# The prompt-packing work in other turns of a software-pipelined loop, and the router logits in another PSUM bank

### What is the reference?

```python
def sm_attn(qq, kk, vv):
    s = scale * np.matmul(qq, kk.transpose(0, 1, 3, 2))
    s = s - np.max(s, axis=-1, keepdims=True)
    a = np.exp(s)
    a = a / (np.sum(a, axis=-1, keepdims=True) + 1e-09)
    return np.matmul(a, vv)

p_packed = sm_attn(p, k, v)                 # batch 8, heads 8, 32 rows of 64 for each head
x = sm_attn(q, p_packed, p_packed)          # 576 queries a head -> x: 4608 tokens x 512
...
h = x @ w_in                                # 512 -> 1024
e = np.exp(h - h_max)
sm = e / (np.sum(e, axis=-1, keepdims=True) + 1e-09)
solu = h * sm
ln = (solu - mu) / np.sqrt(var + 1e-06) * g_ln
y = ln @ w_out                              # 1024 -> 512
...
logits = y @ w_gate                         # 8 experts, top 1
out[mask] = gate_w[mask, None] * (np.maximum(xe @ w1[e], 0.0) @ w2[e])
```

### What does the change do?

Units are made in the odd turns of a pair and multiplied in the even ones behind them, where before they were made in the even turns and multiplied in the odd ones: the last unit of a pair is now multiplied in turn 8 of 9, and there the scores of the next tile stand behind `up_hi`. The logits and their transpose move from bank 2 to bank 7, columns 256 to 511, and with them the wait for `pick`: it goes from `turn_z` (of tile t) to `turn_a` (of tile t + 1). In PE's list `m_half(v, 0)` moves behind the first six chunks of `down_hi` and the second half behind `turn_a`. In VectorE's list `m_lo(v, 0)` stands behind `solu` and `row_sum` and ahead of `pick`, and `pick` ahead of `a_lo`. In ScalarE's list `m_hi`, `squares` and `k_et` move. `m_hi` signals once for both of its instructions.

```diff
--- before.py
+++ after.py
@@ -45,8 +45,8 @@
 
 
 
-RK0 = 2 * P
-LT0, LG0 = 0, P
+LT0, LG0 = 2 * P, 3 * P
+RK0 = LT0
 
 ET0, KS0 = 2 * P, 512 - (S - 512)
 
@@ -197,7 +197,6 @@
         a_ps = ps[:, 7, 0:2 * P]
         x_ps = ps[:, 6, :]
         g_ps = ps[:, 7, :]
-        l_ps = ps[:, 2, :]
 
 
         constants_set, zeroed, small_weights_in, numbers_set, numbers_cast, blanks_set = map(
@@ -290,11 +289,12 @@
         def unit_at(t):
 
             i, m = t // TPP, t % TPP
-            return (i + 1) * HP + m // 2 if 0 <= t < LAST and m % 2 == 0 and m < 8 else None
+            return (i + 1) * HP + m // 2 if 0 <= t < LAST and m % 2 == 1 and m < 8 else None
 
         def m_at(t):
 
-            return unit_at(t - 1)
+            i, m = t // TPP, t % TPP
+            return (i + 1) * HP + m // 2 - 1 if 0 <= t < LAST and m % 2 == 0 and m > 0 else None
 
         def k_bank(u):
 
@@ -641,14 +641,15 @@
                 for s in range(2):
                     nc.scalar.activation(m_rows(u, 0, s, slice(0, F)),
                                          flat(m_bank(u), 0, F)[s * 64:(s + 1) * 64, :],
-                                         ACT.Copy).then_inc(m_hi_done, 2)
+                                         ACT.Copy).then_inc(m_hi_done, 1)
 
             def m_hi(u, h):
                 m_free(act, u)
                 act.wait_ge(m_product, 2 * u + h + 1)
                 for s in range(2):
-                    nc.scalar.activation(m_rows(u, 0, s, slice(h * 512, (h + 1) * 512)),
-                                         ps[s * 64:(s + 1) * 64, m_bank(u), :], ACT.Copy).then_inc(m_hi_done, 1)
+                    mm = nc.scalar.activation(m_rows(u, 0, s, slice(h * 512, (h + 1) * 512)),
+                                              ps[s * 64:(s + 1) * 64, m_bank(u), :], ACT.Copy)
+                mm.then_inc(m_hi_done, 1)
 
             for k in range(0, KF, 2):
                 out_t(k)
@@ -728,7 +729,7 @@
             def copy_lt(t):
                 act.wait_ge(logits_t_done, t + 1)
                 wait(act, logits_turned, t)
-                nc.scalar.activation(lt[:], l_ps[:, LT0:LT0 + P], ACT.Copy).then_inc(logits_copied, 1)
+                nc.scalar.activation(lt[:], g_ps[:, LT0:LT0 + P], ACT.Copy).then_inc(logits_copied, 1)
 
             def exp_l(t):
                 q = t % 2
@@ -761,23 +762,24 @@
                     exp_s(t + 1)
                 if there(t - 1):
                     z_raw(t - 1)
+                if there(t):
+                    exp_h(t)
+                if there(t - 1):
+                    copy_lt(t - 1)
+                if u is not None:
+                    k_exp(u)
                 if v is not None:
                     m_hi(v, 0)
+                if there(t):
+                    squares(t)
+                if u is not None:
+                    k_et(u)
+                if there(t + 1):
+                    a_hi(t + 1)
                 if there(t - 1):
-                    copy_lt(t - 1)
-                if there(t):
-                    exp_h(t)
-                if u is not None:
-                    k_exp(u)
-                    k_et(u)
+                    exp_l(t - 1)
                 if v is not None:
                     m_hi(v, 1)
-                if there(t + 1):
-                    a_hi(t + 1)
-                if there(t):
-                    squares(t)
-                if there(t - 1):
-                    exp_l(t - 1)
                 if LAST <= t < LAST + NCH:
                     first_hi(t - LAST)
                 if there(t - 1):
@@ -899,17 +901,17 @@
                                         ALU.subtract).then_inc(packed_lo, 1)
 
             def first_m_lo(u):
+                dve.wait_ge(m_hi_done, 2 * u + 2)
                 for s in range(2):
-                    dve.wait_ge(m_hi_done, 4 * u + 2 * s + 2)
                     nc.vector.tensor_tensor(m_rows(u, 1, s, slice(0, F)),
                                             flat(m_bank(u), 0, F)[s * 64:(s + 1) * 64, :],
                                             m_rows(u, 0, s, slice(0, F)).bitcast(F32),
                                             ALU.subtract).then_inc(m_lo_done, 1)
 
             def m_lo(u, h):
+                dve.wait_ge(m_hi_done, 2 * u + h + 1)
                 cols = slice(h * 512, (h + 1) * 512)
                 for s in range(2):
-                    dve.wait_ge(m_hi_done, 4 * u + 2 * h + s + 1)
                     mm = nc.vector.tensor_tensor(m_rows(u, 1, s, cols), ps[s * 64:(s + 1) * 64, m_bank(u), :],
                                                  m_rows(u, 0, s, cols).bitcast(F32), ALU.subtract)
                 mm.then_inc(m_lo_done, 1)
@@ -1020,7 +1022,7 @@
 
                 n = 4 * t
                 dve.wait_ge(logits_turned, t + 1)
-                nc.vector.tensor_reduce(lg[:], l_ps[:, LG0:LG0 + P].rearrange("p (k e) -> p e k", k=4)[:, 0:E, :],
+                nc.vector.tensor_reduce(lg[:], g_ps[:, LG0:LG0 + P].rearrange("p (k e) -> p e k", k=4)[:, 0:E, :],
                                         AX.X, ALU.add).then_inc(pick_chain, 1)
                 dve.wait_ge(pick_chain, n + 1)
                 nc.vector.tensor_reduce(tok[:, 1:2], lg[:], AX.X, ALU.max).then_inc(pick_chain, 1)
@@ -1057,24 +1059,25 @@
                     z_lo(t - 1)
                 if there(t):
                     max_h(t)
+                if there(t + 1):
+                    sum_s(t + 1)
                 if u is not None:
                     k_max(u)
-                if v is not None:
-                    m_lo(v, 0)
-                if there(t + 1):
-                    sum_s(t + 1)
                 if there(t):
                     solu(t)
                     row_sum(t)
+                if v is not None:
+                    m_lo(v, 0)
+                if u is not None:
+                    k_sum(u)
+                if there(t - 1):
+                    pick(t - 1)
                 if there(t + 1):
                     a_lo(t + 1)
-                if there(t - 1):
-                    pick(t - 1)
+                if u is not None:
+                    k_pp(u)
                 if v is not None:
                     m_lo(v, 1)
-                if u is not None:
-                    k_sum(u)
-                    k_pp(u)
 
             def e_x_lo(t):
                 dve.wait_ge(e_x_hi_done, t + 1)
@@ -1379,7 +1382,8 @@
                 pe.wait_ge(probs_done, t + 1)
                 if t == 0:
                     pe.wait_ge(m_lo_done, 2 * HP)
-                wait(pe, rank_read, t - 2)
+                if t >= 2:
+                    pe.wait_ge(pick_chain, 4 * (t - 2) + 1)
                 turn(a_ps, sbuf[:].rearrange("p a b -> p (a b)"), 2, probs_turned)
 
             def up_parts(t):
@@ -1436,8 +1440,6 @@
             def turn_z(t):
                 pe.wait_ge(solu_done, t + 1)
                 wait(pe, z_raw_done, t)
-                if t >= 1:
-                    pe.wait_ge(pick_chain, 4 * (t - 1) + 1)
                 if t == 0:
                     pe.wait_ge(packed_lo, HP)
                     pe.wait_ge(keys_kept, HP)
@@ -1445,17 +1447,18 @@
 
             def logits_t(t):
                 pe.wait_ge(z_raw_done, t + 1)
+                wait(pe, rank_read, t)
                 if t == 0:
                     pe.wait_ge(gates_chain, 6)
                 for k in range(KF):
                     g = 32 * (k % 4)
-                    mm = nc.tensor.matmul(l_ps[g:g + 32, LT0:LT0 + P], wog[:, k, :], zraw[:, k * P:(k + 1) * P],
+                    mm = nc.tensor.matmul(g_ps[g:g + 32, LT0:LT0 + P], wog[:, k, :], zraw[:, k * P:(k + 1) * P],
                                           start=(k < 4), stop=(k >= 4))
                 mm.then_inc(logits_t_done, 1)
 
             def turn_logits(t):
                 pe.wait_ge(logits_copied, t + 1)
-                nc.tensor.transpose(l_ps[:, LG0:LG0 + P], lt[:], ident[:]).then_inc(logits_turned, 1)
+                nc.tensor.transpose(g_ps[:, LG0:LG0 + P], lt[:], ident[:]).then_inc(logits_turned, 1)
 
             def rank(t):
 
@@ -1467,7 +1470,9 @@
 
             for t in range(-1, NT + 2):
                 u, v = unit_at(t), m_at(t)
-                if there(t + 1):
+
+                late = v is not None and (t + 1) % TPP == 0
+                if there(t + 1) and not late:
                     scores(t + 1)
                 if v is not None:
                     k_turn_pp(v)
@@ -1475,28 +1480,33 @@
                     rank(t - 2)
                 if there(t):
                     up_hi(t)
+                if late:
+                    scores(t + 1)
+                if there(t):
                     up_lo(t)
                 if u is not None:
                     k_scores(u, t)
+                if there(t - 1):
+                    down_hi(t - 1, range(0, 3))
+                    logits_t(t - 1)
+                    down_hi(t - 1, range(3, 6))
                 if v is not None:
                     m_half(v, 0)
                 if there(t - 1):
```

(20 more changed lines are left out.)

### Where does the old version spend its time?

One profiled execution on the slowest core, in us unless ns is written; L12 is line 12 of the kernel. 1 busy time (PEld: TensorE's weight loads), 2 busy tenths in 40 slices (PEclk: granted clock), 3 DMA queues, 4 the chain that ended last, 5 costly groups with the idle time before them and its releaser, 6 DMA issues.

```text
span 1080.2 us, 20090 instructions
## 1 busy us (share of the span) xinstructions
PE 1010.7 (94%) x5707; PEld 794.1 (74%) x5708; DVE 510.0 (47%) x1219; ACT 444.1 (41%) x767; POOL 287.2 (27%) x637
## 2 busy tenths in 40 slices
PE   7658999999999999999995999999999999999994
PEld 4436777777777777777774788888888888888883
DVE  3345656666666656676655342522252422244221
ACT  3345555555655655555651332421151421133120
POOL 1431222222222222255561121221122221122111
PEclk9659999999999999999997999999999999999998
DMA  9312222122232211521103641511151331111110
GB/s 354 93 33 69 89 84 83 40 89 79 89 98 88 86 37 37 177 67 41 40 31 108 242 148 49 194 39 49 39 194 46 121 115 48 39 39 39 49 39 29
DMA packets 64759, 92.62 MB, mean 86 GB/s; under 512 B 42944, under 2 KB 45120, under 8 KB 64704
## 3 DMA queue, kind: packets, MB, share of 16 engines
q1 hardware_dynamic: 55584, 61.96, 17.9%
q0 software_dynamic: 9120, 29.97, 8.1%
HBM read 70.37 MB, written 21.54 MB: 85 GB/s over the span
## 4 chain that ended last, share of the span: by engine, by line
PE 88%; ACT 3%; issue 3%; DVE 3%; DMA 1%; POOL 1%; SPq 0%; ACTq 0%; POOLq 0%; DVEq 0%
PE ps L1338 40%; PE ps L1424 13%; PE ps L1345 9%; PE ps L1403 7%; PE ps L1412 3%; PE ps L1431 3%; PE ps L1374 2%; PE ps L1303 2%; PE ps L1452 2%; PE ps L1260 2%; PE ps L1280 2%; PE ps L1269 1%; DVE aTr L988 1%; ACT aTr L697 1%; POOL w_in L440 1%
## 5 line engine op out<-in xcount | busy, mean ns | idle before, releaser
L1338 PE MATMUL ps<-W,xr 128*128 (+1 forms) x912 | 223.9, 401 | 2.4 <-DVE xr L1081 2.4
L1338 PE MATMUL ps<-W,zr 128*128 x912 | 222.2, 398 | 2.6 <-DVE zr L1154 2.6
L1338 PEld LDWEIGHTS ps<-W,xr 128*128 128x128 f32 x912 | 169.7, 189 | 41.6 <-DVE xr L1081 1.8
L1338 PEld LDWEIGHTS ps<-W,zr 128*128 128x128 f32 x912 | 168.3, 188 | 41.0 <-issue 2.8
L1424 PE MATMUL ps<-w_out,zr 128*128 128x512 f32 x576 | 149.7, 411 | 0.0
L1424 PEld LDWEIGHTS ps<-w_out,zr 128*128 128x128 f32 x576 | 103.8, 190 | 30.6 <-issue 7.3
L800 ACT ACTIVATE zr<-ps 128x1024 fp32r<-128x1024 f32 x38 | 39.0, 1026 | 196.5 <-PE ps L1345 196.5
L457 POOL TENSOR_TENSOR small<-half 128x1 f32<-128x1 f32 x77 | 21.6, 280 | 344.8 <-DVE yb L1166 195.5
L795 ACT ACTIVATE hbuf<-ps 128x1024 f32<-128x1024 f32 x38 | 38.9, 1024 | 137.1 <-PE ps L1338 137.1
L1081 DVE TENSOR_TENSOR xr<-ps,xr 128x512 fp32r<-128x512 f32 x39 | 26.9, 690 | 144.2 <-ACT xr L790 144.2
L1166 DVE TENSOR_SCALAR yb<-ps,gate 128x512 f32<-128x512 f32 x38 | 28.5, 751 | 137.8 <-PE ps L1338 137.8
(11 more groups left out here) (216 smaller groups left out, 1489.7 us busy)
## 6 DMA issues: line engine op xcount, KB each, us to landing
raw_e<-w_exp SPq DMA_DIRECT2D x48, 512.0 KB, 5.8
qb<-y_sorted POOLq DMA_DIRECT2D x40, 257.0 KB, 3.0
vb<-v_t SPq DMA_DIRECT2D x16, 640.0 KB, 5.5
kb<-k_t SPq DMA_DIRECT2D x16, 576.0 KB, 4.3
qb<-q_t SPq DMA_DIRECT2D x144, 64.0 KB, 3.0
y_sorted<-pad SPq DMA_DIRECT2D x8, 257.0 KB, 4.0
raw_out<-w_moe SPq DMA_DIRECT2D x4, 512.0 KB, 5.2
raw_in<-w_moe SPq DMA_DIRECT2D x4, 512.0 KB, 14.3
```

Of the source, the lines that this page charges most:

```text
L1338: mm = nc.tensor.matmul(dst, lhs[:, a, k * P:(k + 1) * P], rhs(b, cols), start=(first and n == 0), stop=(last and n == 2))
```

### What were the times without the change?

| | |
|---|---|
| time, median of 3 runs | 1081.75 us (1080.2 to 1084.9) |
| the profiled execution's own time | 1081.75 us |
| its span | 1080.2 us |
| PE busy | 1010.7 us (94%) |
| PE weight load busy | 794.1 us (74%) |
| VectorE busy | 510.0 us (47%) |
| ScalarE busy | 444.1 us (41%) |
| GpSimd busy | 287.2 us (27%) |
| share of PE in the chain that ended last | 88% |

### What did the forecast say?

PE was taken as the bound, its work unchanged: 1081.75 - 6.6 (waits given back) + 14.4 (`turn_a`) + 3 (late turns) + 2 (`k_et` in u turns) = 1094.5 us, taken as 1093 for overlapping handovers, range 1083 to 1099.

### Faster or slower?

Slower: a run takes 1.3% more time than it did.

| | before | after |
|---|---|---|
| time, median | 1083.33 us (1080.2 to 1085.55, 4 runs) | 1097.2 us (1095.89 to 1097.94, 4 runs) |
| ratio after / before | | 1.0129, 95% interval 1.0098 to 1.016 |
| span of the profiled execution | 1080.2 us | 1096.1 us |

The account below looks back on a forecast made before the run.

Parts of the forecast that it names:

- what the bank move gives back: In the loop, the hidden layer's transposes' waits for `pick`: 6.6 us in 23 pieces come back, hardly more.
- what the rest of the change costs: Added waits: 14.4 us at `turn_a`, 3 us in three late turns, 2 us in 12 turns of kind u.
- The strongest way to the other side: In v turns VectorE reaches `pick` by `turn_a`: 6.6 us back, nothing added, about 1075.5 us; faster by over 0.5%: 0.15.
- the rival that stays: From the follow-ups: units shifted one turn, scores behind `up_hi`, are the loss; 1095 us or more; no chance given.

### Why was the prediction right?

It said 1093 us with a range of 1083 to 1099, slower; measured were 1097.2 us against 1083.33. Its mechanism, a wait for `pick` behind the unit's copies, is what the runs show. That the number came so near is partly luck: what the bank move gives back and what the rest of the change costs were both set too low, by 4.4 and by 5.6 us, and nearly cancelled. The 1.5 us taken off the sum of 1094.5, because handovers might overlap, had no ground in the rows, and the measured time lies on the other side.

**The main cause.** In the 12 turns that multiply a packed unit into w_in, TensorE stands still for 16.0 us in all (12 waits of 1.2 to 1.6 us) at the transpose of the probabilities. The first half of the unit's product now comes behind six chunks of the output product, so ScalarE's copy (1.20 us), VectorE's subtraction (1.39 us) and the first instruction of `pick` behind it (0.19 us) end after TensorE has used up the seven matmuls that lie between. The forecast was 1.2 us a turn, 14.4 us. Shown by an edit: with that half product alone put back ahead of the output product the kernel took 1085.92 us, 11.3 us less than the changed kernel, and the waits for `pick` fell from 16.0 to 4.9 us. Those 11.3 us come from nine of the 12 turns. In the three late ones (the last unit of a pair, where the next tile's scores stand behind `up_hi`) the edit wins nothing; TensorE then waits at the earlier half product and still at `pick`, and the turn of tile 17 takes 16.16 us either way.

**The wait that is named was not the one that had to go.** Taking `pick` ahead of the subtraction removed every wait for `pick` and won nothing: 1101.67 us. The second half of the product, two transposes further on, writes the bank that the subtraction reads, and waited 14.1 us in its stead. The Trainium skill, page "PSUM — Partial Sum Buffer", section "PSUM bank collisions raise a hardware error", says that two engines must not be in the same bank and quadrant of partitions at once, which is why such waits can't be left out. No run here took one away.

**The give-back was mis-sized.** The prediction set the waits that the bank move takes away at their row, 6.6 us in 23 pieces. With the bank move alone the kernel took 1071.5 us against 1082.37 us for the kernel before beside it, 11 us less. Each wait cost some 0.18 us more than the profile shows as idle: in a turn without a unit 0.18 us was shown, and the next start came 0.36 us later than without the wait. 23 times 0.18 us is 4.1 us, and 6.6 + 4.1 is 10.7 us. By the Trainium skill, page "Perfetto Trace Analysis", section "Tensor Engine Instruction (MATMUL, LD_WEIGHTS)", the ends of TensorE's instructions are estimated and not observed; the traces agree, since a modelled end (476.92 us in the kernel before) lies 0.17 us behind the point where the next matmul starts when nothing holds it.

**The rest of the change costs about 25 us, where 19.4 was forecast.** Against the kernel with the bank move alone the ratios differ by 1.0129 - 0.9897 = 0.0232, 25 us. One pair of batches (tiles 9 to 17) takes 131.55 us, and 123.14 us with the bank move alone, 8.4 us less, and there are three such pairs. In it are the four waits for `pick` (in a plain turn that multiplies a unit, 253.25 - 239.09 = 14.16 us for tile 11 against 227.62 - 214.87 = 12.75 us for tile 10 with the bank move alone); the late turn, in which the next tile's scores stand behind `up_hi`: its chain begins later, and it also waits 0.87 us for the copy of the logits (the forecast had 1 us); and the four turns that make a unit: the turn of tile 10 after the change takes 239.09 - 224.31 = 14.78 us, that of tile 9 or 11 with the bank move alone 214.87 - 200.34 = 14.53 us or 242.05 - 227.62 = 14.43 us. There `k_et` now stands behind `squares`, and the weight load waits 0.2 us for it; the forecast had 0.2 us for what is 0.3. Priced from start to start, the waits for `pick` are an estimated 18 us (16.0, and 12 times 0.17), those for the logits 3.1 us (2.6, and 3 times 0.17) and the turns that make a unit 3.6 us (12 times 0.3), 24.7 us of the 25. So the term that was set lowest is the wait for `pick`, 14.4 us where it is 18.

**Two things weren't foreseen and about cancel.** Turn 0 has no unit work any more. TensorE stands still there for 2.78 us in one piece (it was 2.15 and 0.64 us in two pieces before), and the granted clock falls again, to 0.50 between 87.75 and 91.00 us: between 80 and 110 us it is 0.82, where it was 0.93. The stretches of before and of after (us, TensorE busy and its instructions, weight load, VectorE, ScalarE, GpSimd, granted clock):

```profile
80.00:110.00 30.00, 26.85 (x163) 19.87 (x162) 18.18 (x48) 15.71 (x31) 3.81 (x10) 0.93 0.22 62
```

```profile
80.00:110.00 30.00, 26.87 (x151) 20.90 (x151) 14.47 (x42) 13.66 (x27) 3.84 (x10) 0.82 0.18 52
```

TensorE's rows there after the change:

```profile
87.75 0.69 PE L1348 MATMUL ps<-ident,sbuf 128*128 128x128 f32 x2 [2.78 <-POOL sbuf L461]
88.80 1.97 PE L1348 MATMUL ps<-ident,hbuf 128*128 128x128 f32 x8 [0.35 <-DVE hbuf L1001]
...
94.89 1.10 PE L1416 MATMUL ps<-m_even,aTr 128*128 128x512 f32 x4
```

From 88.80 to 94.89 us the transposes, the scores and `up_hi` take 6.09 us; the same work later in the kernel, at the full clock, takes 0.87 + 0.84 + 1.96 = 3.67 us. These 2.4 us are about what the first pair of batches lost beyond the later ones (8.1 us against 5.8 and 5.6). The Trainium skill, page "TensorE: Matmul & The Clock Gate", section "What's actually happening", says that the slow clock is the default and activity releases it, and the trace agrees: the transposes right behind the wait run at the level of 1.2 GHz (1.76 us for eight), later ones at 2.4 GHz (0.87 us). At the other end, the last turn of before waited 2.00 us for `z_raw`, and the granted clock fell behind it (eight matmuls of 512 columns in 2.90 us, from 564.65 to 567.55, where 1.97 us is usual); after the change three chunks of the output product stand ahead of the logits and fill part of that hole, the wait is 1.08 us, and the clock holds (1.00 between 582 and 586 us, against 0.64 between 564.65 and 567.55 us before). From the start of tile 35 to the last matmul of the ranks it is 572.77 - 551.31 = 21.46 us before and 587.32 - 568.44 = 18.88 us after.

**The strongest way to the other side** was that VectorE would reach `pick` in time in the turns of kind v, 1075.5 us. It didn't with this order, but with the logits in the other bank and the unit work left in the turns and places where it was before, that is what happens: 1071.5 us.

**What stays open.** With the first half product early the changed kernel is still 14.4 us slower than the kernel with the bank move alone (1085.92 against 1071.5). That is more than the place of the half product is worth. Turn by turn the traces put about 7.7 us of it on the three late turns (16.16 us less 0.84 us for a second set of scores, against 12.75 us, 2.57 us each) and 3.6 us on the 12 turns that make a unit; the slow clock at the start is a part too. The late turns and the start come with the shift of the units by one turn, but this shift was not tried by itself, so its price is read from the traces and not shown by an edit. It is the rival that stays: as the whole cause it is out, as a second cause of about the same size the traces speak for it.

### What carries over to other kernels?

When a stage writes a bank that another stage must first drain, count the time from that write through all its copies, and put at least so much of the bound engine's other work between the two uses; moving the first write later by 3.6 us of work (306.33 - 302.76, from the end of `up_lo` to the end of the output product's first six chunks, with the logits between them) ate all the slack that the chain had. Before a consumer is taken forward to end a wait, look for a second wait on the same producer a few instructions further on: it is hidden as long as the first one holds. Price each short wait on TensorE from start to start, against a turn without it, not by the idle time that the row shows.

### What did the runs show of the hardware that was not expected?

- A TensorE wait costs more than its idle time in the profile: 0.18 us shown and 0.36 us lost from start to start in a turn without a unit, and 11 us won where 6.6 us were shown.
- Short pauses can cost the clock, and don't always: with pauses of 0.87 and 1.83 us within 5 us, two of three alike turns had the granted clock fall (0.91 over the 20 us, against 1.00 in the third), and the turn took 18.4 us in place of 16.9; in one of them the granted clock was 0.57 between 212.07 and 215.00 us, where the second pause had ended at 209.73 us. With 0.87 and 1.19 us in the changed kernel it stayed at 1.00 in all three. What sets the two turns apart from the third, no run here shows.
